# Sliding-window attention in front of two expert layers: pairs of heads in 128 rows, plain float32 matmuls

## The chip, the cores and the metric

The kernel runs on one core of one Trainium2 chip. The metric is the time of one launch on the device in microseconds (us). Three runs of the kernel before took 1218.38, 1220.96 and 1221.47 us; the median is 1220.96 us.

## The reference

Three layers follow one another. The change touches the first alone: attention of 4 batches of 8 heads (32 heads), 768 positions, 64 numbers a head, in which a query sees the 128 keys up to its own position and the first 4 keys (the sinks).

```python
scores = scale * np.matmul(q, k.transpose(0, 1, 3, 2))
keep = is_sink | in_window          # pos < 4, or 0 <= query - key < 128
scores = np.where(keep, scores, -1000000000.0)
scores = scores - np.max(scores, axis=-1, keepdims=True)
a = np.exp(scores)
a = a / (np.sum(a, axis=-1, keepdims=True) + 1e-09)
return np.matmul(a, v).astype(np.float32)
```

The 3072 rows of 512 that come out go through a mixture of 8 experts (one expert a row, picked by argmax, width 1024) and then through a dense layer of width 2048. The argmax asks for scores and values close to float32.

## The kernel before

The core works in stages, one after the other: attention, gating and routing, experts, dense layer. The five engines run their own programs in the order in which the code is written, and wait for one another on semaphores.

**Tiling of the attention.** A head is six blocks of 128 queries, numbered u = 0 to 5; one block of one head is a unit. The keys arrive transposed (64 rows) with the four sinks copied in between the blocks, so that a unit's keys are one stretch of 260 columns: 128 of the block before, 4 sinks, 128 of its own. Unit 0 has 128 columns.

**High and low parts.** The score matmul runs in float32r, on rounded operands. So q and k are loaded twice, into rows 0 to 63 and 64 to 127 of `qk_raw` (two DMAs a head, `load_kq`). VectorE rounds them (`high_k`, `high_q`), GpSimd subtracts (`low_k`, `low_q`); `q_hl` then holds the high part of q in its upper 64 rows and the low part in the lower. `score` is two matmuls over 128 rows, one with the high part of k and one with the low.

**From scores to values.** VectorE adds the mask and takes the minimum of the negated row (`mask_min`), ScalarE takes the exponential and sums it (`exp`), TensorE transposes it in two blocks of 128 (`turn`). ScalarE copies the transposed block out in fp16 (`high`), VectorE the rest (`low`). V is split in three bf16 parts over VectorE, GpSimd and ScalarE (`first_v`, `rest_v`, `second_v`, `third_v`). `values` is ten matmuls of 64 columns a unit. One plain float32 matmul a head adds the sinks (L1331), over 16 rows. `invert` and `normalize` divide by the sum.

**Order.** Each engine's order is written by hand. TensorE scores a unit two ahead, transposes a unit three behind, and multiplies the values of the head before (`head`); heads 2 to 29 run as a loop of two heads a turn. SyncE issues the loads of later heads, and with each head one of 28 DMAs that fill result rows with zeros for the expert stage. When all of `x_all` is normalized, SyncE stores it and TensorE begins the gating.

## Time and profile before

| | |
|---|---|
| median of the runs | 1220.96 us |
| the profiled execution, its own time | 1220.35 us |
| its span, first to last instruction | 1218.6 us |
| last instruction of the attention (`x_all`) ends | 264.7 us |
| TensorE matmuls busy (PE) | 1096.9 us (90%) |
| VectorE (DVE), ScalarE (ACT), GpSimd (POOL) busy | 559.2, 456.2, 277.7 us |
| mean granted TensorE clock | 0.97 |

From the page, the span in 40 equal slices of 30.5 us; each digit is a busy share in tenths, and the attention is the first eight to nine digits:

```profile
PE   4777787786489999999995999999999999999998
DVE  5999999987612222322243633322322322322222
```

In a row of the profile "L1290 PE MATMUL bank<-k_hi,q_hl 128*128 128x260" is line 1290 of the kernel, an instruction of TensorE that writes `bank` from the moving operand k_hi and the weights q_hl; 128x260 is the moving operand. PEld are weight loads. Matmuls overlap: a record's duration is its time from start to end, and the distance from one start to the next is what one costs in a row of many. In brackets stands the idle time of the engine ahead of the instruction and what ended it. A plain float32 matmul of the code shows as two MATMUL records, each with a weight load of its own.

### The profile page before, as it was taken

To read this page: it belongs to the slowest core of one execution; us is meant where nothing else is said; L and a number is where in the kernel's file an instruction comes from. 1 tells how busy PE (TensorE), PEld (TensorE's weight loads), DVE (VectorE), ACT (ScalarE), POOL (GpSimd) and SP (SyncE) were. 2 spreads that over 40 slices of the span, in tenths; PEclk is the share of its full clock that TensorE was granted. 3 is DMA by queue.
4 is the path that set the end of the run, shared out by engine and by line. 5 is a ranking of instruction groups with operands and counts; after the bars stand their busy time and mean duration, and the time that the engine had idled before them with its cause. 6 is when DMAs were issued, how large, how long until landed. Compare 5 with 4: busy or idle time off the path is not lost.

```text
span 1218.6 us, 23043 instructions
## 1 busy us (share of the span) xinstructions
PE 1096.9 (90%) x7298; PEld 930.8 (76%) x7299; DVE 559.2 (46%) x1358; ACT 456.2 (37%) x1170; POOL 277.7 (23%) x243
## 2 busy tenths in 40 slices
PE   4777787786489999999995999999999999999998
PEld 3666676664479989888985788888888888888886
DVE  5999999987612222322243633322322322322222
ACT  3777767773311213311152543222222222222222
POOL 5777767730730001200032322100100100000000
PEclk9999989998689999999998999999999999999999
DMA  6777777733885111421112101200200200000000
GB/s 133 200 197 197 200 200 198 196 118 110 326 344 187 34 65 39 172 69 34 34 34 86 35 1 35 70 1 1 69 1 1 69 0 0 34 0 4 31 1 35
DMA packets 47958, 108.50 MB, mean 89 GB/s; under 512 B 8880, under 2 KB 12976, under 8 KB 47408
## 3 DMA queue, kind: packets, MB, share of 16 engines
q1 hardware_dynamic: 43920, 94.90, 25.5%
q0 software_dynamic: 4000, 13.11, 3.2%
q8 instruction: 22, 0.36, 0.1%
q14 instruction: 16, 0.13, 0.0%
HBM read 67.09 MB, written 40.89 MB: 89 GB/s over the span
## 4 chain that ended last, share of the span: by engine, by line
PE 70%; POOL 11%; issue 9%; DVE 3%; DMA 2%; ACT 2%; SPq 1%; POOLq 1%; DVEq 0%; ACTq 0%
PE bank L1533 20%; PE bank L1519 20%; PE bank L1468 13%; PE bank L1481 12%; POOL q_hl L546 4%; POOL v_rest L553 2%; POOL k_lo L542 2%; POOL v L557 2%; DMA w_raw<-in_w 1%; PE bank L1506 1%; PE bank L1456 1%; PE bank L1420 1%; DVE g_lo L1257 1%; DVE g L1254 1%; ACT relu L807 1%
## 5 line engine op out<-in xcount | busy, mean ns | idle before, releaser
L1254 DVE SCALAR_TENSOR_TENSOR g<-relu,bank 128x512 f32<-128x512 f32 x96 | 66.1, 689 | 285.9 <-ACT relu L807 285.9
L807 ACT ACTIVATE relu<-bank,three 128x512 f32<-128x512 f32 x96 | 66.2, 689 | 293.9 <-PE bank L1519 293.9
L1533 PE MATMUL bank<-w_out_hi,g_hi 128*128 128x512 f32 x384 | 152.7, 398 | 2.9 <-DVE g_lo L1257 2.9
L1519 PE MATMUL bank<-yt_hi,w_in_hi 128*128 128x512 f32 x384 | 149.5, 389 | 1.5 <-DVE yt_lo L1236 1.5
L1533 PE MATMUL bank<-w_out_lo,g_hi 128*128 128x512 f32 x384 | 149.8, 390 | 0.0
L1533 PE MATMUL bank<-w_out_hi,g_lo 128*128 128x512 f32 x384 | 149.6, 390 | 0.0
L1519 PE MATMUL bank<-yt_hi,w_in_lo 128*128 128x512 f32 x384 | 149.5, 389 | 0.0
L1519 PE MATMUL bank<-yt_lo,w_in_hi 128*128 128x512 f32 x384 | 149.4, 389 | 0.0
L1206 DVE SCALAR_TENSOR_TENSOR h_lo<-bank,h_hi 128x256 fp32r<-128x256 f32 x112 | 47.4, 424 | 214.8 <-ACT h_hi L773 214.8
L1468 PE MATMUL bank<-xe_hi,w_hi 128*128 128x256 f32 x448 | 129.0, 288 | 6.2 <-DVE xe_lo L1188 4.2
L1290 PE MATMUL bank<-k_hi,q_hl 128*128 128x260 f32 (+1 forms) x192 | 72.7, 379 | 64.3 <-POOL q_hl L546 42.0
L1468 PE MATMUL bank<-xe_hi,w_lo 128*128 128x256 f32 x448 | 127.9, 285 | 0.0
L1468 PE MATMUL bank<-xe_lo,w_hi 128*128 128x256 f32 x448 | 127.9, 285 | 0.0
L773 ACT ACTIVATE h_hi<-bank 128x256 fp32r<-128x256 f32 x112 | 43.0, 384 | 210.7 <-PE bank L1468 210.7
L660 ACT ACTIVATE probs<-s_neg,s_min 128x260 f32<-128x260 f32 (+1 forms) x192 | 94.3, 491 | 61.8 <-DVE s_min L859 59.7
L1290 PEld LDWEIGHTS bank<-k_hi,q_hl 128*128 128x128 f32 x192 | 38.0, 198 | 81.7 <-issue 45.1
L1468 PEld LDWEIGHTS bank<-xe_hi,w_hi 128*128 128x128 f32 x448 | 86.7, 194 | 15.8 <-issue 12.0
L1257 DVE TENSOR_TENSOR g_lo<-g,g_hi 128x512 fp32r<-128x512 f32 x96 | 66.5, 693 | 66.0 <-ACT g_hi L811 66.0
L615 POOL TENSOR_TENSOR w_lo<-w_raw,w_hi 128x512 fp32r<-128x512 f32 x22 | 28.8, 1323 | 273.5 <-ACT w_hi L753 273.4
L1468 PEld LDWEIGHTS bank<-xe_lo,w_hi 128*128 128x128 f32 x448 | 86.9, 194 | 3.3
L1533 PEld LDWEIGHTS bank<-w_out_hi,g_hi 128*128 128x128 f32 x384 | 72.1, 188 | 21.9 <-DVE g_lo L1257 5.9
L1481 PE MATMUL bank<-w_hi,h_hi 128*128 128x512 f32 x208 | 84.4, 406 | 4.4 <-POOL w_lo L615 3.4
(202 smaller groups left out, 2396.1 us busy)
## 6 DMA issues: line engine op xcount, KB each, us to landing
qk_raw<-in_qk_t SPq DMA_DIRECT2D x64, 389.0 KB, 5.1
w_raw<-in_w SPq DMA_DIRECT2D x24, 512.0 KB, 13.1
x_sorted<-zeros SPq DMA_DIRECT2D x20, 512.0 KB, 3.1
xe<-x_sorted SPq DMA_DIRECT2D x14, 512.0 KB, 4.0
y_sorted<-ye SPq DMA_DIRECT2D x14, 512.0 KB, 3.0
v_raw<-in_v SPq DMA_DIRECT2D x32, 192.0 KB, 2.9
x_plain<-x_all SPq DMA_DIRECT2D x4, 1536.0 KB, 13.0
out_y<-od SPq DMA_DIRECT2D x6, 1024.0 KB, 4.3
```

Of the source, the lines that this page charges most:

```text
L546: nc.gpsimd.tensor_tensor(q_hl[0:D, p], q_raw[0:D, p], q_hl[0:D, p], ALU.subtract).then_inc(kq_low, 1)
L660: nc.scalar.activation(probs[:, p, u, 0:w], s_neg[:, u % 3, 0:w], ACT.Exp, bias=s_min[:, p, u:u + 1], scale=-1.0, accum_out=p_sum[:, p, u: ...
L773: nc.scalar.activation(h_hi[:, j % 2, :], bank[j % 2][:, 0:TE], ACT.Relu).then_inc(h_high, 1)
L807: nc.scalar.activation(relu3[:, j % 2, :], bank[j % 2][:], ACT.Relu, bias=three[:]).then_inc(f_relu, 1)
L1206: nc.vector.scalar_tensor_tensor(h_lo[:, j % 2, :], bank[j % 2][:, 0:TE], 0.0, h_hi[:, j % 2, :], ALU.max, ALU.subtract).then_inc(h_low_re ...
L1254: nc.vector.scalar_tensor_tensor(g6[:, j % 2, :], relu3[:, j % 2, :], 6.0, bank[j % 2][:], ALU.min, ALU.mult).then_inc(g6_ready, 1)
L1257: nc.vector.tensor_tensor(g_lo[:, j % 2, :], g6[:, j % 2, :], g_hi[:, j % 2, :], ALU.subtract).then_inc(g_low_ready, 1)
L1290: nc.tensor.matmul(dst, lhs, k_hi[:, p, lo:lo + w], start=True, stop=False)
L1468: last = nc.tensor.matmul(bank[j % 2][:, 0:TE], w[:, c, j * P:(j + 1) * P], x[:, c, :], start=n == 0, stop=n == 3 * KC - 1)
L1481: last = nc.tensor.matmul(bank[4 + r][:], h[:, j % 2, r * P:(r + 1) * P], w[:, j, :], start=j == 0 and n == 0, stop=j == J1 - 1 and n == 2)
L1519: last = nc.tensor.matmul(bank[j % 2][:], w[:, c, j * P:(j + 1) * P], y[:, p, c, :], start=n == 0, stop=n == 3 * KC - 1)
L1533: last = nc.tensor.matmul(bank[4 + r][:], g[:, j % 2, r * P:(r + 1) * P], w[:, j, :], start=j == 0 and n == 0, stop=j == J2 - 1 and n == 2)
```

## The change

Two heads are now one pair. q and k of both arrive in one DMA, the first head in rows 0 to 63 and the second in rows 64 to 127 of `qk_raw`, three pairs deep. All splits are gone: `score` is one plain float32 matmul for each head over its own 64 rows, `turn` transposes four blocks into one bank, ScalarE copies 512 columns at once (`copy_turned`), VectorE those of u = 0 together with the sinks (`copy_first`). V stays float32 and gets a 65th column of ones (`with_ones`, GpSimd), so that the values' matmul also gives the row sums; `values` is two plain float32 matmuls for each head and unit. The sinks of both heads are two matmuls over 16 rows each a pair (`sink_values`), with all of V's sink rows loaded once at the start. `normalize` takes both heads at once. The loops are written out: no branch is left in the attention. PAIRS is 16, UNITS 96, DV 65, SUNK 4, SROWS 16, and t = 6 i + u numbers the units of all pairs. SyncE issues two zero fills with each pair.

```diff
--- before.py
+++ after.py
...
-        qk_raw = sf("qk_raw", [P, 2, QK])
...
-        v_raw = sf("v_raw", [P, 2, BLOCKS, D])
-        q_hl = sf("q_hl", [P, 2, S], F32R)
-        k_hi = sf("k_hi", [P, 2, KEXT], F32R)
...
+        qk_raw = sf("qk_raw", [P, 3, QK])
+        v_raw = sf("v_raw", [P, 2, 2, BLOCKS, D])
+        v_one = sf("v_one", [P, 2, 2, BLOCKS, DV])
+        v_band = sf("v_band", [64, PAIRS, SUNK, DV])
+        band_form = sf("band_form", [64, SUNK, DV])
+        s_neg = sf("s_neg", [P, 3, 2, WIDE])
+        s_min = sf("s_min", [P, 2, BLOCKS, 2])
...
+        CONSTS = 5
...
-            def load_kq(n, p, free):
-                if free:
-                    sp.wait_ge(kq_low, 2 * (n - 1))
-                for half in range(2):
-                    sp.dma_start(qk_raw[half * D:(half + 1) * D, p, :], qk_t[n, :, :]).then_inc(kq_loaded[p], 16)
-
...
+            def load_pair(i):
+                if i >= 3:
+                    sp.wait_ge(scores, 2 * BLOCKS * (i - 2))
+                sp.dma_start(qk_raw[:, i % 3, :], qk_t[2 * i:2 * i + 2, :, :].rearrange("n d s -> (n d) s")
+                             ).then_inc(kq_loaded[i % 3], 16)
+
...
+            def with_ones(i):
+                pool.wait_ge(v_loaded[i % 2], 16 * (i // 2 + 1))
+                if i >= 2:
+                    pool.wait_ge(pv_done, (i - 1) * BLOCKS)
+                nc.gpsimd.tensor_copy(v_one[:, i % 2, :, :, 0:D], v_raw[:, i % 2]).then_inc(v_ready, 1)
+
+            def pack_sinks(i):
+                pool.wait_ge(exp_done, 2 * (i + 1) * BLOCKS)
+                if i >= 2:
+                    pool.wait_ge(turned, (i - 1) * BLOCKS + 1)
+                nc.gpsimd.tensor_copy(p_sink[:, i % 2, 0:2, 0:SROWS].rearrange("p a (u s) -> p a u s", s=SINKS),
+                                      probs[:, :, 2:BLOCKS, P:STEP]).then_inc(sink_packed, 1)
...
+            def exp(t):
+                i, u = t // BLOCKS, t % BLOCKS
                 w = P if u == 0 else WIDE
-                act.wait_ge(masked, g + 1)
-                if free and u == 0:
-                    act.wait_ge(turned, (n - 1) * BLOCKS)
-                    act.wait_ge(den_ready, n - 1)
-                nc.scalar.activation(probs[:, p, u, 0:w], s_neg[:, u % 3, 0:w], ACT.Exp, bias=s_min[:, p, u:u + 1],
-                                     scale=-1.0, accum_out=p_sum[:, p, u:u + 1]).then_inc(exp_done, 1)
-
...
+            def copy_turned(t):
+                i, u = t // BLOCKS, t % BLOCKS
+                act.wait_ge(turned, t + 1)
+                if i >= 1:
+                    act.wait_ge(pv_done, t - BLOCKS + 1)
+                nc.scalar.copy(pt[:, u, :], pt_bank[t % 2][:]).then_inc(copied_act, 1)
...
-            def low(m, u):
-                g = m * BLOCKS + u
-                w = P if u == 0 else 2 * P
-                dve.wait_ge(pt_high, g + 1)
-                nc.vector.scalar_tensor_tensor(pt_lo[:, u, 0:w], pt_bank[u % 3][:, 0:w], P_SCALE,
-                                               pt_hi[:, u, 0:w], ALU.mult, ALU.subtract).then_inc(pt_low, 1)
...
+            def copy_first(i):
+                t = i * BLOCKS
+                lo, hi = 0 if i < PAIRS else 2 * P, 3 * P if i > 0 else 2 * P
+                dve.wait_ge(turned, t + 1)
+                if i >= 1:
+                    dve.wait_ge(pv_done, t - BLOCKS + 1)
+                    dve.wait_ge(pair_summed, i - 1)
+                nc.vector.tensor_copy(pt[:, 0, lo:hi], pt_bank[t % 2][:, lo:hi]).then_inc(copied_dve, 1)
+
+            def normalize(i):
+                dve.wait_ge(pair_summed, i + 1)
+                both = banks[:, 6:8, 0:BLOCKS * DV].rearrange("p a (u d) -> p a u d", d=DV)
+                nc.vector.tensor_scalar(p_den[:], both[:, :, :, D], 1e-9, None, ALU.add).then_inc(den_ready, 1)
+                dve.wait_ge(den_ready, i + 1)
+                nc.vector.reciprocal(p_rec[:], p_den[:]).then_inc(rec_ready, 1)
+                dve.wait_ge(rec_ready, i + 1)
+                b, h = 2 * i // HB, 2 * i % HB * D
+                nc.vector.tensor_tensor(x_all[:, b, :, h:h + 2 * D].rearrange("p u (a d) -> p a u d", a=2),
+                                        both[:, :, :, 0:D], p_rec[:].unsqueeze(3).broadcast_to([P, 2, BLOCKS, D]),
+                                        ALU.mult).then_inc(pair_out, 1)
...
             dve.sem_inc(normalized, 1)
 
             def band_attention():
...
-            def score(n, p, u):
-                g = n * BLOCKS + u
+            def score(t):
+                i, u = t // BLOCKS, t % BLOCKS
                 if u == 0:
-                    pe.wait_ge(kq_low, 2 * (n + 1))
-                if not (isinstance(n, int) and g < 3):
-                    pe.wait_ge(masked, g - 2)
+                    pe.wait_ge(kq_loaded[i % 3], 16 * (i // 3 + 1))
+                if t >= 2:
+                    pe.wait_ge(masked, 2 * (t - 1))
                 lo, w = (0, P) if u == 0 else ((u - 1) * STEP, WIDE)
-                dst = s_bank[u % 3][:, 0:w]
-                lhs = q_hl[:, p, u * P:(u + 1) * P]
-                nc.tensor.matmul(dst, lhs, k_hi[:, p, lo:lo + w], start=True, stop=False)
-                nc.tensor.matmul(dst, lhs, k_lo[:, p, lo:lo + w], start=False, stop=True).then_inc(scores, 1)
...
+            def wait_copied(t):
+                i, u = t // BLOCKS, t % BLOCKS
                 if u == 0:
-                    last = nc.tensor.transpose(pt_bank[0][:, 0:P], probs[:, p, 0, 0:P], ident[:])
+                    pe.wait_ge(copied_dve, i + 1)
                 else:
-                    nc.tensor.transpose(pt_bank[u % 3][:, 0:P], probs[:, p, u, 0:P], ident[:])
-                    last = nc.tensor.transpose(pt_bank[u % 3][:, P:2 * P], probs[:, p, u, STEP:WIDE], ident[:])
+                    pe.wait_ge(copied_act, i * (BLOCKS - 1) + u)
+
+            def turn(t):
+                i, u = t // BLOCKS, t % BLOCKS
+                if t >= 2:
+                    wait_copied(t - 2)
+                if t < UNITS:
+                    pe.wait_ge(exp_done, 2 * (t + 1))
+                    n = 0
+                    for a in range(2):
+                        for lo in ((0,) if u == 0 else (0, STEP)):
+                            last = nc.tensor.transpose(pt_bank[t % 2][:, n * P:(n + 1) * P], probs[:, a, u, lo:lo + P], ident[:])
+                            n += 1
+                if u == 0 and i >= 1:
+                    pe.wait_ge(sink_packed, i)
+                    last = nc.tensor.transpose(pt_bank[t % 2][:, 2 * P:3 * P],
+                                               p_sink[:, (i - 1) % 2].rearrange("p a s -> p (a s)"), ident[:])
                 last.then_inc(turned, 1)
 
-            def values(m, p, u, turns):
-                g = m * BLOCKS + u
+            def values(t):
+                i, u = t // BLOCKS, t % BLOCKS
                 if u == 0:
-                    pe.wait_ge(v_split, m + 1)
-                    if not (isinstance(m, int) and m < 2):
-                        pe.wait_ge(normalized, m)
-                pe.wait_ge(pt_low, g + 1)
-                dst = o_bank[p][:, u * D:(u + 1) * D]
-                first = u == 0
-                blocks = ((0, 0),) if u == 0 else ((0, u - 1), (1, u))
-                for c, kb in blocks:
-                    hi = pt_hi[:, u, c * P:(c + 1) * P]
-                    lo = pt_lo[:, u, c * P:(c + 1) * P]
-                    for w, part in ((hi, v1), (hi, v2), (hi, v3), (lo, v1), (lo, v2)):
-                        last = nc.tensor.matmul(dst, w, part[:, p, kb, :], start=first, stop=False, skip_group_check=True)
-                        first = False
+                    pe.wait_ge(v_ready, i + 1)
+                    if i >= 1:
+                        pe.wait_ge(pair_out, i)
+                wait_copied(t)
+                n = 0
+                for a in range(2):
+                    dst = o_bank[a][:, u * DV:(u + 1) * DV]
+                    for kb in ((0,) if u == 0 else (u - 1, u)):
+                        last = nc.tensor.matmul(dst, pt[:, u, n * P:(n + 1) * P], v_one[:, i % 2, a, kb, :],
+                                                start=u == 0, stop=False, skip_group_check=True)
+                        n += 1
                 last.then_inc(pv_done, 1)
-                if u == BLOCKS - 1:
-                    pe.wait_ge(sink_copied, m + 1)
-                    pe.wait_ge(band_loaded[p], 16 * (BLOCKS - 2) * turns)
-                    nc.tensor.matmul(o_bank[p][:, 2 * D:BLOCKS * D].rearrange("p (u d) -> p u d", d=D), sink_t[:],
-                                     v_band[:, p], start=False, stop=True, skip_group_check=True).then_inc(head_out, 1)
-
-
-            def head(n, p, i, more=True):
-                for u in range(BLOCKS):
-                    if u + 2 < BLOCKS:
-                        score(n, p, u + 2)
-                    elif more:
-                        score(n + 1, 1 - p, u + 2 - BLOCKS)
-                    if u < 3:
-                        turn(n - 1, 1 - p, u + 3)
-                    else:
-                        turn(n, p, u - 3)
-                    values(n - 1, 1 - p, u, i + p)
+
+            def sink_values(i):
+                pe.wait_ge(copied_dve, i + 2)
+                if i == 0:
+                    pe.wait_ge(band_loaded, 16 * 2 * SUNK)
+                for a in range(2):
+                    rows = slice(32 * a, 32 * a + SROWS)
+                    last = nc.tensor.matmul(o_bank[a][:, 2 * DV:BLOCKS * DV], pt[rows, 0, 2 * P:3 * P],
+                                            v_band[rows, i].rearrange("p u d -> p (u d)"),
+                                            start=False, stop=True, skip_group_check=True)
+                last.then_inc(pair_summed, 1)
 
             pe.wait_ge(consts, CONSTS)
...
-                pairs(pe, 2, HEADS - 2, head)
-                head(HEADS - 2, 0, HEADS // 2 - 1)
-                head(HEADS - 1, 1, HEADS // 2 - 1, False)
-                for u in range(BLOCKS):
-                    if u < 3:
-                        turn(HEADS - 1, 1, u + 3)
-                    values(HEADS - 1, 1, u, HEADS // 2)
+                for t in range(-2, UNITS + 3):
+                    i, u = t // BLOCKS, t % BLOCKS
+                    if t + 2 < UNITS:
+                        score(t + 2)
+                    if 0 <= t <= UNITS:
+                        turn(t)
+                    if u == 2 and i >= 1:
+                        sink_values(i - 1)
+                    elif u >= 4 and 0 <= t < UNITS:
+                        values(t + u - 8)
+                        values(t + u - 7)
+                    elif u == 0 and i >= 1:
+                        values(t - 2)
+                        values(t - 1)
 
...
```

Where the values stand on TensorE moves. Before, each unit's scores are followed by two transposes and ten matmuls on values (a turn of the loop, from its first unit; L1290 and L1291 are the scores, L1307 and L1308 the transposes, L1325 the values):

```order
L1290 MATMUL bank<-k_hi,q_hl 128x260 [waits masked]
L1291 MATMUL bank<-k_lo,q_hl 128x260
L1295 REGISTER_ALU
L1297 REGISTER_ALU [waits exp_done]
L1307 MATMUL bank<-ident,probs 128x128 [waits pt_low]
L1308 MATMUL bank<-ident,probs 128x128
L1325 MATMUL bank<-v,pt_hi 128x64 [waits pt_low]
L1325 MATMUL bank<-v,pt_hi 128x64 x2
L1325 MATMUL bank<-v,pt_lo 128x64 x2
L1325 MATMUL bank<-v,pt_hi 128x64 x3
L1325 MATMUL bank<-v,pt_lo 128x64 x2
```

In the changed kernel TensorE runs the step u = 0 of a pair, and the start of u = 1, like this (L1158 scores, one row for each head; L1177 transposes; L1181 the transposed sinks; L1196 values; L1207 sinks on values):

```order
L1158 MATMUL banks<-qk_raw 128x260 [waits masked]
L1158 MATMUL banks<-qk_raw 128x260
L1177 MATMUL banks<-ident,probs 128x128 [waits exp_done,copied_act]
L1177 MATMUL banks<-ident,probs 128x128
L1181 MATMUL banks<-ident,p_sink 128x128 [waits sink_packed]
L1196 MATMUL banks<-v_one,pt 128x65 [waits copied_act]
L1196 MATMUL banks<-v_one,pt 128x65 x3
L1196 MATMUL banks<-v_one,pt 128x65 [waits copied_act]
L1196 MATMUL banks<-v_one,pt 128x65 x3
L1158 MATMUL banks<-qk_raw 128x260 [waits masked]
L1158 MATMUL banks<-qk_raw 128x260
L1177 MATMUL banks<-ident,probs 128x128 [waits exp_done,copied_act]
```

The scores of a unit are now two matmuls over different rows, and the values come in groups: two units each at the steps u = 4, 5 and 0, none at 1, 2 and 3.

On VectorE before, from one mask to the next, with a copy for the low part and the rounding of q between them (L859 is the mask, L847 `low`, L841 `high_q`):

```order
L859 ISA s_neg,s_min<-bank,mask 128x128 [waits exp_done]
L859 ISA s_min 128x1
L847 SCALAR_TENSOR_TENSOR pt_lo<-bank,pt_hi 128x256 [waits pt_high]
L841 CAST q_hl<-qk_raw 128x768
L852 REGISTER_ALU
L854 REGISTER_ALU [waits scores]
L859 ISA s_neg,s_min<-bank,mask 128x260 [waits exp_done]
```

and after, around `normalize` of a pair (L771 is the mask, one for each head; L788 to L793 `normalize`):

```order
L771 ISA s_neg,s_min<-banks,mask 128x260 [waits scores,exp_done]
L771 ISA s_min 128x1
L771 ISA s_neg,s_min<-banks,mask 128x260 [waits scores]
L771 ISA s_min 128x1
L788 TENSOR_SCALAR p_den<-banks 128x12 [waits pair_summed]
L790 RECIPROCAL p_rec<-p_den 128x12 [waits den_ready]
L793 TENSOR_TENSOR x_all<-banks,p_rec 128x2x6x64 [waits rec_ready]
```

The work of VectorE on the splits and on the low parts is gone; the masks stay.

## Rows read from the trace of the kernel before

**Rows 1.** Busy time by stretch; columns: stretch, length, PE, PEld, DVE, ACT, POOL, clock, DMA, GB/s.
```profile
106.20:121.60 15.40, 11.98 (x164) 10.39 (x163) 15.15 (x49) 11.45 (x43) 10.90 (x9) 1.00 0.73 198
168.00:175.00 7.00, 7.00 (x55) 5.94 (x55) 6.41 (x23) 3.54 (x15) 4.54 (x3) 0.53 0.84 217
660.00:674.00 14.00, 3.60 (x16) 3.28 (x16) 6.50 (x10) 3.54 (x7) 8.93 (x9) 0.54 0.38 113
```

**Rows 2.** Chain of work that ended last, start and length in us, two turns apart.
```profile
149.47 1.76 POOL q_hl L546
...
164.88 1.76 POOL q_hl L546
```

**Rows 3.** Waits from 22 to 264 us: total, times, longest.
```profile
PE bank L1290 <- POOL q_hl L546: 42.0, 28, 1.6
```

**Rows 4.** Groups by shape, 0 to 350 us: busy us, mean ns, then idle before.
```profile
L660 ACT ACTIVATE probs<-s_neg,s_min 128x260 f32<-128x260 f32 x160 | 81.8, 511 | 54.7 <-DVE s_min L859 52.6
...
L859 DVE CUSTOM_DVE_ANT_0 s_neg<-bank,mask 128x260 f32<-128x260 f32 x160 | 67.0, 419 | 3.2 <-ACT probs L660 0.4 <-PE bank L1291 0.2
...
L1290 PE MATMUL bank<-k_hi,q_hl 128*128 128x260 f32 x160 | 62.1, 388 | 11.3 <-DVE s_min L859 11.3
...
L859 DVE DVE_READ_ACCUMULATOR2_ANT s_min<- 128x1 f32 x192 | 15.2, 79 | 0.0
...
L738 ACT CAST xt_hi<-bank 128x512 fp32r<-128x512 f32 x24 | 13.8, 584 | 11.1 <-PE bank L1420 11.1
...
L872 DVE TENSOR_SCALAR p_den<-p_sum 128x6 f32<-128x6 f32 x32 | 12.8, 399 | 0.1
```

**Rows 5.** TensorE in order of time: start us, length, last of the values, sinks, next scores.
```profile
122.02 0.25 PE L1325 MATMUL bank<-v,pt_hi 128*128 128x64 bf16 x3
122.11 0.22 PE L1325 MATMUL bank<-v,pt_lo 128*128 128x64 bf16 x2
122.26 0.69 PE L1331 MATMUL bank<-v_band,sink_t 16*128 16x256 f32 x2
122.88 0.39 PE L1290 MATMUL bank<-k_hi,q_hl 128*128 128x260 f32 x1
123.11 0.29 PE L1291 MATMUL bank<-k_lo,q_hl 128*128 128x260 f32 x1
123.23 0.27 PE L1307 MATMUL bank<-ident,probs 128*128 128x128 f32 x1
123.34 0.27 PE L1308 MATMUL bank<-ident,probs 128*128 128x128 f32 x1
```

**Rows 6.** The sinks' matmul L1331 alone: duration ns min/median/max.
```profile
L1331 PE MATMUL bank<-v_band,sink_t x64: 373/478/792, 29.8 to 263.7; 16*128 16x256 f32 x64
```

**Rows 7.** All engines at the start, in order of time.
```profile
0.87 0.96 POOL L506 MEMSET zeros<- 128x1024 f32 x1
...
6.37 0.13 POOL L537 MEMSET mask<- 128x4 f32 x2
...
8.00 0.57 DVE L838 CAST k_hi<-qk_raw 128x788 fp32r<-128x788 f32 x1 [2.45 <-DMA qk_raw<-in_qk_t]
...
11.46 0.53 PE L1290 MATMUL bank<-k_hi,q_hl 128*128 128x260 f32 x1
...
14.47 0.28 DVE L859 CUSTOM_DVE_ANT_0 s_neg<-bank,mask 128x128 f32<-128x128 f32 x1
...
21.41 0.57 DVE L838 CAST k_hi<-qk_raw 128x788 fp32r<-128x788 f32 x1 [4.70 <-DMA qk_raw<-in_qk_t]
...
22.98 1.34 DVE L841 CAST q_hl<-qk_raw 128x768 fp32r<-128x768 f32 x1
```

**Rows 8.** The last instruction of the attention.
```profile
264.16 0.56 DVE L881 TENSOR_TENSOR x_all<-bank,p_rec 128x384 f32<-128x384 f32 x1 [1.25 <-PE bank L1331]
```

**Rows 9.** DMA issues: count, KB each, median us to landing.
```profile
qk_raw<-in_qk_t SPq DMA_DIRECT2D x64, 389.0 KB, 5.1
x_sorted<-zeros SPq DMA_DIRECT2D x20, 512.0 KB, 3.1
```

More of the change, by code:

```diff
@@ L555, in third_v @@
[L555 to L578 removed]
+            halves = [band_form[32 * a:32 * a + 32, :, D] for a in range(2)]
@@ L580, in all_keys @@
+            def band_attention():
+                with_ones(0)
+                with_ones(1)
+                for i in range(PAIRS):
+                    pack_sinks(i)
+                    if i + 2 < PAIRS:
+                        with_ones(i + 2)
             def all_keys():
@@ L718, in all_keys_head @@
+            def band_attention():
+                for t in range(UNITS + 1):
+                    if t < UNITS:
+                        exp(t)
+                    if t % BLOCKS == 0 and t > 0:
+                        copy_turned(t - 1)
+                    elif t % BLOCKS > 1:
+                        copy_turned(t - 1)
             def all_keys_head(n, b, h):
@@ L1293, in turn @@
-            def turn(m, p, u):
-                g = m * BLOCKS + u
-                pe.wait_ge(exp_done, g + 1)
-                if not (isinstance(m, int) and g < 3):
-                    pe.wait_ge(pt_low, g - 2)
-                if u == 2 and not (isinstance(m, int) and m == 0):
-                    pe.wait_ge(sink_copied, m)
-                if u == BLOCKS - 1:
-                    pe.wait_ge(sink_packed, m + 1)
-                    nc.tensor.transpose(sink_bank, p_sink[:, p, :],
-                                        ident[:]).then_inc(sink_turned, 1)
+                for a in range(2):
+                    rows = slice(a * D, (a + 1) * D)
+                    nc.tensor.matmul(s_bank[2 * (t % 2) + a][:, 0:w], qk_raw[rows, i % 3, u * P:(u + 1) * P],
+                                     qk_raw[rows, i % 3, S + lo:S + lo + w], start=True, stop=True).then_inc(scores, 1)
```

348 lines of the change are left out of this document (94 added, 254 removed).

## The prediction

> **What bounds the kernel now.** I read the slices of the page first: the attention fills the first 265 us, and everything behind it is code that the change doesn't touch. The reader is to see there that VectorE stands at nine tenths through that whole stretch and TensorE at eight. Second, the busy time by stretch: in one turn of the loop (one pair of heads) VectorE works 15.15 of 15.40 us, TensorE 11.98, ScalarE 11.45 and GpSimd 10.90 [rows 1]. Third, the chain of waits: it returns to the same piece of GpSimd after 164.88 - 149.47 = 15.41 us [rows 2]. So a pair costs 15.41 us, and 16 pairs 246.6 us. Fourth, the waits: TensorE stands 28 times for GpSimd's low part of q, 42.0 us in all [rows 3]. VectorE, full, hands out the rounded parts late, GpSimd subtracts late, and TensorE sits idle once a head. Last, the end: x_all is finished at 264.16 + 0.56 = 264.72 us [rows 8], and the remaining 1218.6 - 264.7 = 953.9 us follow it.
>
> **What the change takes away.** Per pair VectorE loses the roundings of q, k and V and the copies of the low part. What stays: twelve masks of at most 0.419 + 0.079 us [rows 4], 6.0 us; one copy of 384 columns out of PSUM, about 0.55, as the 384 columns of a normalize take 0.56 [rows 8]; `normalize` over both heads, 2 x 0.56 = 1.12, with two small operations of at most 0.40 each [rows 4]. Sum 8.5 of 15.4 us. ScalarE: twelve exponentials of at most 0.511 and five copies of 512 columns at 0.584 [rows 4], 9.1 us. GpSimd: a copy of 768 columns, 1.76 [rows 2], and a small one. DMA: q and k in half the bytes, 2 x 389 KB a pair instead of 4 [rows 9]; the zero fills stay at two a pair. None of these is near 15 us. TensorE becomes the engine that sets the pace, and the question is what a pair costs it.
>
> **TensorE, the prices.** The sinks' matmul is the only plain float32 one in the trace. Its first record has a median of 478 ns, its second 373 at the least [rows 6]: 0.105 us of weight load stand ahead of the first, none ahead of the second. From its start to that of the next scores pass 122.88 - 122.26 = 0.62 us, and both records together are 0.69 [rows 5]. A record ends some 0.16 us after its last column (transposes of 0.11 us pitch have records of 0.27). So 0.69 - 0.105 - 0.16 leaves 0.425 for two streams of 256 columns: 0.213 us each, 0.217 for 260 columns, 0.107 for 128. Behind the streams 0.62 - 0.105 - 0.425 = 0.09 us are empty. Ahead as well: three of the values' matmuls take 0.09 us (122.02 to 122.11), so the two at 122.11 should be followed at 122.17, and the sinks start at 122.26. The 16-row block thus costs 0.09 us on entry, 0.09 on exit, and a weight load that nothing hides.
>
> These rows are of a 16-row block. The Trainium skill (TensorEngine Tiling (Array Packing), Key Properties) says that a change of the tiling mode drains TensorE; by that rule the 64-row scores pay the same seven times a pair, and the trace agrees for 16 rows with its two gaps of 0.09 us. Without it a pair would be 1.3 us cheaper.
>
> Transposes follow one another after 0.11 us [rows 5], which is about the 0.105 of a weight load. A value matmul of 65 columns streams 0.213 x 65/256 = 0.054 us in each of its two passes, less than its weight load; I take 0.11 a pass, like the transposes. Bounds: 0.054 if loads cost nothing, 0.16 if load and stream add up, against which stands the second record of the sinks, with its load hidden.
>
> **The scores of two heads.** Nothing in the trace shows two matmuls on different rows of the array. Each head's matmul is two passes of 0.217 us. One behind the other the two heads take 0.87 us, side by side 0.43. I take the middle, 0.65: the passes are issued in order, so the second head's first pass can run only beside the first head's second. Each head has its own rows and its own PSUM bank, so nothing that both need forbids it. The Trainium skill (TensorE: Matmul & The Clock Gate, Part 3) has matmuls on different row groups run concurrently, starting about 4 ns apart; with passes in order that is 0.65 us too, and no run shows it yet.
>
> **A pair.** Passes over 128 rows: 5 x 4 + 2 transposes, one of the sinks, and 22 value matmuls of two passes: 67 x 0.11 = 7.37 us. Five blocks of scores: 0.09 + 0.105 + 0.65 + 0.09, and 0.054 for the stream that the block ahead leaves to drain: 0.99 each, 4.95. The scores of u = 0, three passes of 0.107: 0.66. The sinks' block, priced like a block of scores: 0.99. Sum P = 13.97, say 14.0 us against 15.41. Waits inside: at the steps 1, 2 and 3 without values TensorE needs some 1.43 us a unit and ScalarE 2 x 0.511 + 0.584 = 1.6, but the steps 4, 5 and 0 take some 2.9 us, and scores run two units ahead, so ScalarE catches up. `normalize` delays the next mask by 2 us; the unit's transposes come 4 us later. I put these waits at nothing inside a pair; if ScalarE's 1.6 showed in full, it would be 3 x 0.17 = 0.5 us a pair.
>
> **Start and end.** Before, the constants are complete at 6.5 us and the first mask starts at 14.47 [rows 7]. After, GpSimd also fills 1560 columns (1.5 us at 0.96 for 1024 [rows 7]) and does some small operations, 0.6: constants at 8.7. VectorE then copies 4160 columns of the sinks' form: 3.0 us at 0.57 for 788, 7.3 at 1.34 for 768 where GpSimd works beside it [rows 7]. First mask at 12 to 16, I take 13.0. Steady work begins 0.7 later at 13.7, less 1.7 us of scores that are done by then: 13.7 + 16 x 14.0 - 1.7 = 236.0. Early passes run at the lower clock (a score record of 0.53 us at 11.46 against a mean of 0.388 [rows 4, 7]); some 6 us at half speed cost 3. Early waits 1. End: copies on ScalarE and VectorE that nothing covers, 0.6 + 0.6 with handovers of 0.15, and `normalize`, 2.0: 3.5. Sum 243.5 us, against 264.7: 21.2 less. The stall of VectorE at 21.41, 4.70 us for a load [rows 7], is gone, with three pairs loaded ahead; it is contained in these sums.
>
> **Sum.** The profiled execution took 1220.35 us, 0.6 below the median of 1220.96. 1220.35 - 21.2 = 1199.1; I say 1199.
>
> **Clock.** The stage holds one stretch at the lower level, 1.2 GHz for nearly all of 168 to 175 us (0.53 [rows 1]), and the pace held because VectorE set it. After, each microsecond at half speed costs half of one, but TensorE is also busier, 13 of 14 us instead of 12 of 15.4. The later one at 660 to 674 us (0.54) lies between two stages and may move by a few us either way. I take 4 us for both in the range.
>
> **The rivals.**
> *The heads' scores don't overlap.* Five blocks cost 0.217 more, that of u = 0 0.107, the sinks 0.217: P = 14.0 + 1.41 = 15.4 us, as before. 16 x 1.41 = 22.6: 1221.7 us. For it: no row shows an overlap. Against: separate rows and banks.
> *Neither overlap nor a hidden load: slower.* At each of the seven changes of head inside a block the second head's weight load also stands bare, 7 x 0.105 = 0.7: P = 16.1, and 1199.1 + 16 x 2.1 = 1233 us. It decides from the point where P passes 15.4. For it: the load at the start of the sinks' block is bare. Against: the load of its second pass is not.
> *Overlap, but ScalarE's pace shows* at the steps without values: P = 14.5, 1207 us. For it: 1.6 us against 1.43. Against: the slack above.
> *The gain is not in the splits.* If VectorE's masks slowed TensorE through late semaphores, VectorE would still be at its limit; 8.5 us of work a pair speak against it, and I give it no chance of its own beyond the others.
>
> **How the numbers follow.** Overlap 0.52 (1199, its own range 1189 to 1206); overlap with ScalarE's pace 0.12 (1207); no overlap 0.19 (1221.7 +- 4); slower 0.17 (1228 to 1240). A measurement of this kernel tells 0.3%, 3.7 us, from no change. Faster: 0.64 and 0.04 of the no-overlap case, 0.68; same 0.11; slower 0.17 and 0.04, 0.21. The range 1187 to 1226 leaves out about 0.02 below and 0.16 above.
>
> **What would show it.** In the changed profile: TensorE busy nearly without idle time, VectorE at 55% of the attention; the period of a pair 14.0 us; the start of the second head's first pass 4 to 20 ns behind the first head's second (overlap) or 0.2 behind (none); value passes 0.11 us apart; gaps of 0.09 us plus a bare load on both sides of each block of scores; the first mask at about 13 us, x_all finished at about 243. I am wrong if value passes lie 0.16 apart (P up 2.2), if the blocks of scores cost more than 1.0 us, if the clock of this stage falls below 0.95, or if TensorE waits for ScalarE at steps 1 to 3 for more than 0.5 us a pair.

## The result and the profile after

The changed kernel takes 1170.43 us (median of 4 runs, 1169.45 to 1171.37) against 1220.06 in the same rounds: ratio 0.9594, interval 0.9577 to 0.9611. In a second set it took 1168.80 us, ratio 0.9561 (0.9539 to 0.9584). That is 4.1% faster, some 50 us; 1199 was forecast, and the range ended at 1187. The sign was right, the size was less than half.

The profiled execution of the changed kernel has a span of 1169.7 us. Its last attention instruction tells where the time came from (all engines in order of time; start, length):

```profile
212.28 0.71 PE L1207 MATMUL banks<-v_band,pt 16*128 16x260 f32 x4
213.04 0.17 DVE L788 TENSOR_SCALAR p_den<-banks 128x12 f32<-128x12 f32 x1 [2.09 <-PE banks L1207]
...
213.51 0.96 DVE L793 TENSOR_TENSOR x_all<-banks,p_rec 128x768 f32<-128x768 f32 x1
```

x_all is complete at 214.5 us, against 264.7 before [rows 8]: 50.2 us earlier. What follows takes 955.2 us against 953.9. So the whole gain lies in the attention. Its pace, from the chain of waits of the changed kernel (start, length, always the values at u = 4):

```profile
108.05 1.29 PE banks L1196 x12
...
120.47 1.29 PE banks L1196 x12
...
132.89 1.29 PE banks L1196 x12
```

A pair takes 12.42 us, against 15.41 [rows 2]. 16 x 2.99 = 47.8 us; start and end give the other 2.4. Who is busy, from 60 to 160 us of the changed kernel (stretch, length, PE, PEld, DVE, ACT, POOL, clock, DMA, GB/s):

```profile
60.00:160.00 100.00, 100.00 (x768) 76.92 (x765) 48.87 (x225) 60.46 (x137) 8.29 (x16) 1.00 0.59 182
```

TensorE is busy without a break, VectorE half the time instead of 98% [rows 1]. The waits have turned round: before, TensorE waited for GpSimd [rows 3]; now VectorE waits for TensorE's scores.

```profile
DVE s_neg L771 <- PE banks L1158: 93.8, 64, 2.2
POOL p_sink L536 <- ACT probs L629: 91.2, 16, 12.2
```

TensorE itself in order of time, from the end of one step to the sinks. The distance from one start to the next is what to read:

```profile
121.69 0.71 PE L1158 MATMUL banks<-qk_raw 64*128 64x260 f32 x4
122.33 0.66 PE L1177 MATMUL banks<-ident,probs 128*128 128x128 f32 x4
122.82 1.90 PE L1196 MATMUL banks<-v_one,pt 128*128 128x65 f32 x16
124.65 0.71 PE L1158 MATMUL banks<-qk_raw 64*128 64x260 f32 x4
...
129.95 0.71 PE L1207 MATMUL banks<-v_band,pt 16*128 16x260 f32 x4
130.58 0.71 PE L1158 MATMUL banks<-qk_raw 64*128 64x260 f32 x4
131.22 0.66 PE L1177 MATMUL banks<-ident,probs 128*128 128x128 f32 x4
131.81 0.49 PE L1158 MATMUL banks<-qk_raw 64*128 64x128 f32 x4
132.23 0.66 PE L1177 MATMUL banks<-ident,probs 128*128 128x128 f32 x4
```

Four passes of scores (two heads, two passes each) take 122.33 - 121.69 = 0.64 us with the gap behind them. One load of 0.105, two streams of 0.217 and a gap of 0.09 make 0.63: there is room for two streams, not for three. The two pairs of passes lie side by side. The sinks' block is the same (130.58 - 129.95 = 0.63). Sixteen value passes take 1.83 us with a gap of 0.09 behind them, 0.109 each without it.

### The profile page after: what moved, and what is told of

It reads as the page before. It is cut to its first block, busy times and chain, and to the rows that moved or that the text cites. A ratio compares the mean times of both kernels' runs of the same rounds, so it can differ in the third digit from the quotient of the medians.

```text
span 1169.7 us, 17935 instructions
## 1 busy us (share of the span) xinstructions
PE 1101.7 (94%) x6226; PEld 914.2 (78%) x6227; DVE 416.6 (36%) x1038; ACT 395.5 (34%) x770; POOL 127.3 (11%) x155
## 4 chain that ended last, share of the span: by engine, by line
PE 89%; DVE 3%; DMA 2%; ACT 2%; POOL 1%; issue 1%; POOLq 0%; SPq 0%; ACTq 0%; DVEq 0%
PE banks L1396 21%; PE banks L1382 21%; PE banks L1331 14%; PE banks L1344 12%; PE banks L1196 7%; PE banks L1158 5%; PE banks L1177 5%; DMA w_raw<-in_w 2%; PE banks L1283 1%; PE banks L1369 1%; PE banks L1319 1%; PE banks L1207 1%; DVE g_lo L1125 1%; DVE g L1122 1%; ACT relu L737 1%
## 5 line engine op out<-in xcount | busy, mean ns | idle before, releaser
L1396 PE MATMUL banks<-w_out_hi,g_hi 128*128 128x512 f32 x384 | 152.7, 398 | 2.9 <-DVE g_lo L1125 2.9
L1382 PE MATMUL banks<-yt_hi,w_in_hi 128*128 128x512 f32 x384 | 149.5, 389 | 1.5 <-DVE yt_lo L1104 1.5
L1396 PE MATMUL banks<-w_out_lo,g_hi 128*128 128x512 f32 x384 | 149.7, 390 | 0.0
L1396 PE MATMUL banks<-w_out_hi,g_lo 128*128 128x512 f32 x384 | 149.7, 390 | 0.0
L1382 PE MATMUL banks<-yt_hi,w_in_lo 128*128 128x512 f32 x384 | 149.5, 389 | 0.0
L1382 PE MATMUL banks<-yt_lo,w_in_hi 128*128 128x512 f32 x384 | 149.4, 389 | 0.0
L1331 PE MATMUL banks<-xe_hi,w_hi 128*128 128x256 f32 x448 | 129.0, 288 | 6.2 <-DVE xe_lo L1056 4.2
L1331 PE MATMUL banks<-xe_lo,w_hi 128*128 128x256 f32 x448 | 127.8, 285 | 0.0
L1331 PE MATMUL banks<-xe_hi,w_lo 128*128 128x256 f32 x448 | 127.8, 285 | 0.0
L771 DVE CUSTOM_DVE_ANT_0 s_neg<-banks,mask 128x260 f32<-128x260 f32 (+1 forms) x192 | 68.9, 402 | 93.8 <-PE banks L1158 93.8
L1331 PEld LDWEIGHTS banks<-xe_hi,w_hi 128*128 128x128 f32 x448 | 86.8, 194 | 15.7 <-issue 12.0
L1331 PEld LDWEIGHTS banks<-xe_lo,w_hi 128*128 128x128 f32 x448 | 86.8, 194 | 3.4
L1331 PEld LDWEIGHTS banks<-xe_hi,w_lo 128*128 128x128 f32 x448 | 86.7, 194 | 0.0
```

The source lines that it names most:

```text
L771: nc.vector.tensor_tensor_reduce(out=s_neg[:, t % 3, a, 0:w], in0=s_bank[2 * (t % 2) + a][:, 0:w], in1=mask[:, min(u, 2), 0:w], scale=-(D ...
L1331: last = nc.tensor.matmul(bank[j % 2][:, 0:TE], w[:, c, j * P:(j + 1) * P], x[:, c, :], start=n == 0, stop=n == 3 * KC - 1)
L1382: last = nc.tensor.matmul(bank[j % 2][:], w[:, c, j * P:(j + 1) * P], y[:, p, c, :], start=n == 0, stop=n == 3 * KC - 1)
L1396: last = nc.tensor.matmul(bank[4 + r][:], g[:, j % 2, r * P:(r + 1) * P], w[:, j, :], start=j == 0 and n == 0, stop=j == J2 - 1 and n == 2)
```

## The experiments

All times of the attention below are from the profiled executions; a pair's time is the distance between the same instructions of two pairs in the chain of waits.

**Are the heads side by side?** Both heads on the same 64 rows:

```diff
-                    rows = slice(a * D, (a + 1) * D)
+                    rows = slice(0, D)
```

> The changed kernel, with the second head's score matmul reading the first head's 64 rows, so that both heads of a unit use the same rows of the array (the second head's scores are then those of the first; amount of work unchanged). Theory (the two heads of a unit run wholly side by side because they sit on different rows): the block of scores grows from 0.64 to 1.07 us, a pair from 12.42 to 12.42 + 5 x 0.434 + 0.214 = 14.8 us, the kernel by 16 x 2.38 = 38 us to about 1208 us. Rival (the block is short because plain float32 passes of 64 rows are cheaper than those of the sinks, not because they overlap): no change, 1170 us.

Measured: 1408.3 us, 200 us more than either theory allowed. TensorE in that run, chain of waits:

```profile
101.97 1.04 PE banks L1177 x4
103.02 1.17 PE banks L1207 x4
104.18 2.03 PE banks L1158 x4
```

Four transposes take 1.04 us instead of some 0.5, the untouched sinks 1.17 instead of 0.63: everything runs at half speed, 1.2 GHz, through the whole attention (it ends at 451.9 us; what follows takes 955.1, as in the changed kernel). The clock column shows 1.00 all through this stretch, so here the clock has to be read from durations. The price of the overlap can still be read, but only against a block at the same clock.

The same edit with 40 matmuls on ones ahead of the attention:

```diff
+            pe.wait_ge(consts, 1)
+            for _ in range(40):
+                nc.tensor.matmul(bank[7][:, 0:P], ones[:], ones[:], start=True, stop=True)
```

> Both heads of a unit on the same 64 rows (as in the first experiment, whose TensorE ran at 1.2 GHz through the whole attention), with the 40 matmuls ahead of it. Theory (overlap of the two heads is worth 0.434 us a block of 260 columns and 0.214 for u = 0, and the rest of the 240 us was the clock): with the clock at 2.4 GHz a pair takes 14.8 us and the kernel about 1208 less the 2 to 5 us of the start. If the clock stays low again: 1400 us, and the price of the overlap is to be read from blocks at the same clock only.

Measured: 1209.5 us (1208.9 to 1217.4, the profiled execution the longest). The clock rises this time, and a pair takes 14.80 us:

```profile
93.49 1.29 PE banks L1196 x12
94.77 1.07 PE banks L1158 x4
...
108.29 1.29 PE banks L1196 x12
```

The block has grown from 0.64 to 1.07, by 0.43, a pair by 2.38, as expected to the hundredth. The overlap is shown, and its size: 16 x 2.38 = 38 us. The stage as a whole says the same: the attention ends at 248.2 us, and at 211.0 in a run further down that has the same 40 matmuls and the heads side by side: 37 us.

**Are the passes in order?** The forecast said so. The second head cut to 128 columns:

```diff
+                    wa = P if a == 1 and t >= 4 else w
...
```

> The changed kernel, with the second head's score matmul cut to 128 columns from unit 4 on (columns 128 to 259 of its bank keep old values). Tells how passes of the two heads are ordered. Theory A (each half of the rows has its own order): the second head's second pass starts 0.107 us after its first, ahead of the first head's second pass at 0.217; the block still takes 0.64 us, kernel 1170 us. Theory B (one common order in which passes of the two heads alternate): the second head's second pass starts 7 ns behind the first head's second, at 0.224 us; the block still takes 0.64 us. The time tells nothing between the two, the starts do.

Two executions took 1167.1 and 1332.6 us; the second, the one with the profile, ran its attention at 1.2 GHz, so a stream of 260 columns takes 0.434 us and one of 128 takes 0.214. TensorE's records in it, seen up to 121.60, up to 121.72 and up to 121.93 us (the count is that of the records begun):

```profile
121.32 0.80 PE L1159 MATMUL banks<-qk_raw 64*128 64x260 f32 x2
121.32 0.80 PE L1159 MATMUL banks<-qk_raw 64*128 64x260 f32 x3
121.32 1.23 PE L1159 MATMUL banks<-qk_raw 64*128 64x260 f32 x4
```

Two passes begin at once. A third has begun by 121.72, 0.40 us in, while the first head's first stream of 0.434 us is still running; the fourth follows before 121.93. Seen in finer steps the third begins between 121.70 and 121.71 and the fourth between 121.91 and 121.92: 0.21 us apart, which is the difference between the two streams (0.434 - 0.214). So the third is the second head's second pass, ahead of the first head's. In one common order the second head's second pass would be the last and none could begin before the first stream ends. Each half of the rows goes through its own passes in its own order. This order is read at 1.2 GHz alone.

**What does a change of tiling cost?** Scores over all 128 rows for both heads (sums of both heads' scores; passes and columns unchanged):

```diff
-                    rows = slice(a * D, (a + 1) * D)
+                    rows = slice(0, P)
```

> The changed kernel, with both heads' score matmuls over all 128 rows (each then sums both heads' scores; the number of passes and columns is unchanged). No change of tiling mode is left around the scores, only around the sinks, and no overlap either. Theory (a block of 64-row scores pays 0.09 us on each side and a bare load of 0.105): four passes of 0.217 and nothing else, 0.87 us a block in place of 0.73, a pair 12.42 + 5 x 0.14 - 0.08 = 13.0 us, the kernel about 1180 us, some 27 us faster than with both heads on the same 64 rows. Rival (64-row blocks pay no change of mode): the same time as with both heads on the same 64 rows, about 1208 us.

Measured: 1179.5 us, ratio 0.9652; a pair takes 13.10 us:

```profile
108.65 1.07 PE banks L1158 x4
...
121.75 1.07 PE banks L1158 x4
```

Four streams in a row, no overlap, no change of tiling except at the sinks. Against 14.80 us for both heads on the same 64 rows, which has six blocks more that are entered from full height and left again: 1.70 / 6 = 0.28 us for each such block, in sum the 0.09 + 0.105 + 0.09 of the forecast. Where it lies is seen with the same piece of both, first over 128 rows, then both heads on the same 64:

```profile
125.27 1.09 PE L1158 MATMUL banks<-qk_raw 128*128 128x260 f32 x4
126.20 0.60 PE L1177 MATMUL banks<-ident,probs 128*128 128x128 f32 x4
126.64 1.90 PE L1196 MATMUL banks<-v_one,pt 128*128 128x65 f32 x16
```

```profile
124.30 1.14 PE L1158 MATMUL banks<-qk_raw 64*128 64x260 f32 x4
125.38 0.66 PE L1177 MATMUL banks<-ident,probs 128*128 128x128 f32 x4
125.87 1.90 PE L1196 MATMUL banks<-v_one,pt 128*128 128x65 f32 x16
```

The block takes 1.08 us instead of 0.93, the transposes behind it 0.49 instead of 0.44, and the other 0.09 is the gap ahead of the block. So splitting the rows gains 2.38 us a pair by overlap and pays 1.70 for it; net 0.68 us a pair, 11 us over 16 pairs. The attentions as wholes end 8.4 us apart, at 222.9 and 214.5.

The same from the other side, the sinks over 64 rows for each head, so that they share a block with the scores behind them:

```diff
...
-                    rows = slice(32 * a, 32 * a + SROWS)
+                    rows = slice(64 * a, 64 * a + 64)
```

> The changed kernel with the sinks' matmuls over 64 rows for each head (48 of them zero) instead of 16, so that they share the tiling of the scores that follow them at once. Theory (each change of tiling costs 0.09 us and a load that nothing hides): one change a pair less, 0.2 us, 16 x 0.2 = 3 us faster than the changed kernel. Rival (what is empty between blocks is a wait for the block's last result, not a change of tiling): no difference.

```profile
127.65 0.71 PE L1207 MATMUL banks<-v_band,pt 64*128 64x260 f32 x4
128.19 0.60 PE L1158 MATMUL banks<-qk_raw 64*128 64x260 f32 x4
```

The sinks now take 0.54 us instead of 0.63 and the scores behind them 0.54 instead of 0.64; a pair takes 12.22 us, 0.20 less. The attention ends at 211.1 us, 3.4 earlier. The kernel took 1167.4 us, ratio 0.9554 (0.9532 to 0.9576) against 0.9561 of the changed kernel in the same rounds: the stage shows the gain, the total can't tell it.

> The changed kernel unchanged, on the chip and in the rounds of the three runs behind it, to compare them with. Two of the runs so far held TensorE at the lower clock, 1.2 GHz, through the whole attention (both heads on the same rows, twice; unequal widths, once in two executions). Theory (the lower clock at the start is released by 20 us in this kernel): 1170 us every time. Rival (the changed kernel can be caught at the lower clock as well): at least one execution some 160 us longer.

1168.8 us (1167.9 to 1171.2): no execution was caught at the low clock. Eight timed ones of this kernel in all show none.

**What does a value pass cost?** Values 128 columns wide instead of 65:

```diff
-                    dst = o_bank[a][:, u * DV:(u + 1) * DV]
+                    dst = o_bank[a][:, u * DV:u * DV + P]
...
```

> The changed kernel with the values' matmuls 128 columns wide instead of 65 (neighbouring columns of V, so sums in PSUM mix; same number of passes and loads). Theory (a value pass costs its weight load, 0.105 to 0.111 us, and the stream hides behind it): 128 columns stream in 0.107 us, still about the load: a pass 0.111 to 0.115 us, the kernel within 5 us of 1170. Rival (load and stream add up, or the stream sets the pace): 44 passes of 0.053 us more a pair, 16 x 2.3 = 37 us slower.

1171.1 us, ratio 0.9569; a pair 12.58 us, 0.16 more for 44 passes of nearly double width. The stream lies behind the weight load: load and stream added up would have been 0.05 us more a pass.

**Does VectorE still matter?** An addition of 520 columns ahead of each unit's masks:

```diff
...
+                nc.vector.tensor_tensor(spare[:], mask[:, 0:2, :], mask[:, 1:3, :], ALU.add).then_inc(spare_done, 1)
```

> The changed kernel with an addition of 520 columns on VectorE ahead of each unit's masks (into a spare buffer). About 0.66 us a unit, 4.0 us a pair: VectorE's busy share of the attention goes from a half to some 80%. Theory (TensorE alone sets the pace now, masks are done long before they are needed): within 3 us of 1170. Rival (part of the gain is that VectorE answers sooner): slower by a good part of 16 x 4.0 = 64 us, at least 15.

```profile
60.00:160.00 100.00, 100.00 (x766) 76.83 (x765) 77.12 (x275) 61.11 (x139) 8.38 (x17) 1.00 0.59 182
```

VectorE goes from 49 to 77% busy, and the kernel takes 1172.2 us (ratio 0.9581), the pair 12.42 us as without it. TensorE alone sets the pace.

**What held the kernel before?** VectorE's roundings of q and k cut to 256 columns:

```diff
...
-                nc.vector.tensor_copy(q_hl[:, p], q_raw[:, p]).then_inc(kq_high, 1)
+                cols = S if isinstance(n, int) and n < 2 else 2 * P
+                nc.vector.tensor_copy(q_hl[:, p, 0:cols], q_raw[:, p, 0:cols]).then_inc(kq_high, 1)
```

> The kernel before, with VectorE's roundings of q and k cut from 768 and 788 to 256 columns each from head 2 on (the other columns keep the high part of an older head, so the scores are off). Everything else is done. Theory (VectorE, busy 15.15 of 15.40 us a pair, set the pace): a head loses about 0.9 us of the rounding of q and 0.7 of that of k on VectorE, 3.2 us a pair, until TensorE (11.98 us busy) or GpSimd take over: a pair 12.6 to 13.4 us, the kernel 32 to 45 us faster, 1175 to 1188 us. Rival (GpSimd's subtractions and TensorE's waits for them set the pace by themselves): under 10 us faster.

1204.7 us, ratio 0.9859 (0.9798 to 0.9919): 17 us, between the theory's 32 to 45 and the rival's 10; a pair 14.32 us. The roundings did not shrink with their columns (groups by shape, 60 to 240 us, first the kernel before, then this run):

```profile
L841 DVE CAST q_hl<-qk_raw 128x768 fp32r<-128x768 f32 x24 | 33.0, 1376 | 0.0
...
L838 DVE CAST k_hi<-qk_raw 128x788 fp32r<-128x788 f32 x24 | 28.7, 1196 | 0.0
```

```profile
L843 DVE CAST q_hl<-qk_raw 128x256 fp32r<-128x256 f32 x25 | 27.0, 1078 | 0.0
L839 DVE CAST k_hi<-qk_raw 128x256 fp32r<-128x256 f32 x25 | 23.7, 946 | 0.0
```

Then GpSimd's subtractions cut to 256 columns each and VectorE left whole:

> The kernel before, with GpSimd's subtractions for the low parts of q and k cut to 256 columns each from head 2 on (VectorE's roundings are whole; low parts of the other columns keep old values, so the scores are off). Cutting VectorE's roundings to a third had shortened them only from 1.38 to 1.08 us and from 1.20 to 0.95. Theory (VectorE's roundings last as long as they do because GpSimd works at the same time; VectorE sets the pace): with GpSimd's 1.8 us operations down to about 0.65 the roundings go towards 0.55 us, VectorE saves 2 to 3 us a pair, a pair 12.5 to 13.5 us, the kernel 25 to 40 us faster than before. Rival (VectorE's load is what it is, GpSimd has no part in it): VectorE stays at 15.1 us a pair and the time within 5 us of before.

1194.6 us, ratio 0.9782 (0.9759 to 0.9805), a pair 13.82 us. In its groups:

```profile
L841 DVE CAST k_hi<-qk_raw 128x788 fp32r<-128x788 f32 x24 | 29.4, 1226 | 0.0
...
L844 DVE CAST q_hl<-qk_raw 128x768 fp32r<-128x768 f32 x24 | 13.0, 544 | 0.0
```

A third of GpSimd's columns brings VectorE's rounding of q from 1.38 to 0.54 us, though VectorE's own instruction is the same; that of k stays at 1.23, and VectorE stays 98% busy, as it does in the run ahead. In both runs a pair became shorter by what VectorE's roundings lost: 2 x (0.30 + 0.25) = 1.10 us against 1.09 measured, and 2 x (0.83 - 0.03) = 1.60 against 1.59. So VectorE did set the pace, and part of its load was GpSimd working beside it; by what means GpSimd lengthens VectorE's instruction the runs don't show. Cutting GpSimd's work was worth more (27 us) than cutting VectorE's (17). The change removes both.

**The start.** The 40 matmuls alone:

> The changed kernel with 40 bf16 matmuls of 128 columns on a matrix of ones ahead of the attention, while TensorE waits for the constants (6 to 10 us). Theory (some 6 to 9 us of the attention's start run at half speed): the clock rises a few us earlier than at 19.8 us, the kernel is 2 to 5 us faster. Rival (the start is set by masks and exponentials, not by TensorE): no difference.

The attention ended at 211.0 us, 3.5 earlier, as expected of the start. Yet the kernel took 1176.9 us, ratio 0.9631, 8 us more than the changed kernel in the same rounds, where 2 to 5 less were expected. The loss is behind the attention, 964.4 us there against 955.2: with stretches that begin where each run's attention ends, 85.5 to 125.5 us behind it, the changed kernel first and the run with 40 matmuls second:

```profile
300.00:340.00 40.00, 39.77 (x256) 35.63 (x255) 9.89 (x20) 8.28 (x19) 0.00 (x0) 1.00 0.82 310
```

```profile
296.50:336.50 40.00, 33.53 (x199) 30.05 (x199) 8.21 (x16) 7.12 (x16) 0.00 (x0) 0.91 0.70 268
```

The first expert tiles did 199 matmuls instead of 256, at a clock of 0.91, and TensorE was idle 6 us. The idle time came first: it is a single wait that begins at a clock of 1.00, and the clock is down only in the next stretch of 5 us. The matmul behind the wait, again the changed kernel first, and then the two stretches of that run that hold the wait:

```profile
308.95 0.38 PE L1331 MATMUL banks<-xe_hi,w_hi 128*128 128x256 f32 x1 [0.22 <-issue]
```

```profile
309.50 0.58 PE L1334 MATMUL banks<-xe_hi,w_hi 128*128 128x256 f32 x1 [6.45 <-issue]
```

```profile
301.50:306.50 5.00, 1.55 (x7) 0.94 (x5) 1.00 (x2) 0.58 (x1) 0.00 (x0) 1.00 1.02 398
306.50:311.50 5.00, 2.00 (x9) 2.01 (x10) 0.00 (x0) 0.00 (x0) 0.00 (x0) 0.65 1.03 359
```

"issue" means that the profile shows nothing that TensorE waited for. Three runs have the 40 matmuls, and all three wait there, 4.1 to 6.7 us; what follows the attention takes 960.8 to 967.5 us in them and 952.6 to 955.2 in every other version of the changed kernel. An earlier end of the attention is not the cause: with the sinks over 64 rows it also ends at 211.1, and 953.7 us follow. The three also fetch more code (40 packets on the instruction queue, 30 in those others), and in the run shown the DMA engines are full during the wait (share 1.02 and 1.03 above). That TensorE waits for its own code there would fit, but no run tests it.

**Two units at a step.**

```diff
-                for t in range(-2, UNITS + 3):
+                for t in range(-2, UNITS + 3, 2):
...
```

> The changed kernel with TensorE working two units at a step: scores of two units in one block, then both units' transposes, then values (two units at u = 0, four at u = 4). Three blocks of scores a pair instead of six, so three times less the 0.09 + 0.105 + 0.09 us of a change of mode: 0.85 us a pair less on TensorE. Theory (TensorE is bound by its own sum): 16 x 0.85 = 14 us faster at best, 1157; less what it waits for the masks of the second unit at u = 2, up to 0.5 us a pair, so 1157 to 1166. Rival (the handover over one step is too short with four masks of 0.5 us in a row): 1170 or slower.

1210.2 us, ratio 0.9888: 40 us slower than the changed kernel.

```profile
130.07 0.71 PE L1158 MATMUL banks<-qk_raw 64*128 64x260 f32 x4 [1.80 <-DVE s_min L771]
...
141.27 0.49 PE L1158 MATMUL banks<-qk_raw 64*128 64x128 f32 x4
143.56 0.71 PE L1158 MATMUL banks<-qk_raw 64*128 64x260 f32 x4 [1.80 <-DVE s_min L771]
```

Once a pair TensorE waits 1.80 us for the mask of unit 5, which stands behind `normalize` on VectorE. This pair takes 13.49 us, 11.69 without the wait: the fewer blocks did save 0.7 us, and the wait took more. At this pace 16 pairs would be 17 us longer than in the changed kernel; the attention ends 43 us later. The clock, 1.00 in this stage of the changed kernel from 19.8 us on, is down in it (20 to 60 and 60 to 200 us):

```profile
20.00:60.00 40.00, 36.33 (x202) 30.53 (x202) 12.24 (x56) 17.27 (x41) 2.29 (x5) 0.67 0.58 183
60.00:200.00 140.00, 123.83 (x907) 103.82 (x907) 56.75 (x261) 69.67 (x159) 9.36 (x18) 0.90 0.46 145
```

So most of the loss in this stage came with the low clock. A second form, with unit 4 turned ahead of the scores, `normalize` behind the mask of unit 5, the sinks over 64 rows and the 40 matmuls:

> Three edits on the changed kernel: TensorE at two units a step as before, but with unit 4 transposed ahead of the next scores and VectorE's normalize behind the mask of unit 5; the sinks over 64 rows right ahead of a block of scores; the 40 matmuls at the start. TensorE's sum a pair: 67 passes of 0.111, blocks of 1.59, 0.93 and 1.16 us: 11.1, and a wait of about 0.6 for the masks of units 4 and 5: 11.7 against 12.42, 11 us faster than the changed kernel. The start alone (40 matmuls) was 7 us slower, so 1165 us. The first form of it was 40 us slower than the changed kernel: it waited 1.8 us a pair, and its clock fell to 1.2 GHz in parts of the stage. Rival (a wait of even 0.6 us a pair brings the low clock back): 1180 us or more.

1180.3 us, ratio 0.9666, where 1165 was expected. That is the time of the rival, but not for its reason: from 20 to 200 us the clock was 1.00. A pair took 12.55 us; the wait was 1.14 us where 0.6 was counted, and ate the shorter blocks. The attention ended at 215.0 us, as in the changed kernel, and the loss is the one behind it that comes with the 40 matmuls, 960.8 us. No version beat the changed kernel by more than can be measured.

## Why the prediction was wrong

**What bounds the kernel, and what takes over: right.** VectorE was the bound, TensorE is it now. VectorE keeps some 6.1 us a pair (48.87% of 12.42), not 8.5: the masks take 4.3 instead of 6.0, as their records overlap and were added at full length, and `normalize` with its two small operations 1.35 instead of 1.92. It had no effect.

**The prices of TensorE: right but for the transposes.** A gap of 0.09 us on either side, a bare load of 0.105, streams of 0.217, 0.109 to 0.11 a value pass. The 0.28 us for a block entered from full height and left again came out of the two runs over 64 and 128 rows.

**"The passes are issued in order": wrong, and the main failure.** The forecast took 0.65 us for two heads' streams, the middle between its ends of 0.43 and 0.87. It is 0.43. Worth 0.217 us in five blocks and in the sinks and 0.107 in one: 1.41 us a pair, 22.6 of the 29 us by which the attention ended earlier than forecast (214.5 against 243.5). The end at 0.43 was written down and then left out of the rivals and of the range; with it, a pair of 12.6 us and 1177 us would have been inside. The sentence of the Trainium skill (TensorE: Matmul & The Clock Gate, Part 3) that matmuls on different row groups run concurrently is borne out here: start to start within one record's rounding, and a block no longer than one head's.

**The 0.054 us at the end of each block: wrong.** The 0.09 us ahead of the next block was read from the pitch of the passes and already contains that stream. Charged seven times, 0.38 us a pair, 6 us. With both corrected the sum is 12.2 us; 12.42 were measured. The last 0.2 lies mostly in the transposes, put at 0.11 a pass: four of them behind a block of scores take 0.49 to 0.50 us, not 0.44, some 0.05 us in each of six groups, while there is one gap less than counted, as the sinks are followed by scores at once. Over 128 rows the same four take 0.44, so this too belongs to the change of tiling; the runs don't show why it falls there.

**Start: mis-sized.** First mask at 11.26 us, not 13.0; VectorE's copy of 4160 columns took 2.32 us. Start and end together came to 15.8 us, not 19.5. So the 29 us add up: 22.6 for the order of the passes, 6 for the double charge and 3.7 here, less the unforeseen 0.24 us a pair, 3.8. The clock rose by 20 us, and the start was worth 3.5 us, near the 3 of the sum.

**ScalarE's pace at the steps without values: right at nothing**, and no chance was due to it. The rivals of no overlap and of a bare load at each change of head are excluded by the blocks of 0.64 us.

## What to carry to other kernels

Two matmuls on separate halves of the rows cost one here, but each block of them between full-height matmuls cost 0.28 us, so that the overlap of 2.38 us a pair left 0.68. Giving neighbouring small matmuls the same height saved 0.20 us a pair. Grouping such blocks shortens TensorE's own work, but both tries here lost it again to a wait for masks or exponentials: count the handover before you group. When an engine is full, look at what runs beside it: VectorE's rounding fell from 1.38 to 0.54 us when GpSimd did less. When a price has two ends far apart, keep both in the range, the cheaper one too.

## What the runs showed that was not expected

- TensorE ran a whole attention at 1.2 GHz in three executions of two variants (1408 us twice, 1333 once; one of each is profiled), and not in others of the same work: 1167 us for the same code, 1209 with 40 matmuls ahead. The clock column read 1.00 in that stretch; only durations told it (0.22 us a value pass instead of 0.11). What decides it stays open.
- An edit at the start moved the rest: 3.5 us gained in the attention became a loss of 8 us in the kernel, for the most part one wait of 6.4 us, with the clock lower behind it, in code that nobody touched. A few us of gain in a stage must be read in that stage.
- VectorE's roundings kept 1.08 and 0.95 us at a third of their columns, while GpSimd subtracted beside them.
